# Second layer's down products of a fused attention and two-layer kernel: block products in sets of seven for 2048 of the 2304 tokens, with two scratch copies of weight sums

### Which function is being tuned?

```python
# q, k, v: (4, 8, 576, 64); attn: w1 (1, 32), b1 (32), w2 (32, 8); 2304 tokens, model width 512
scores = q @ k.T / sqrt(64)                                   # per batch and head, 576x576
x = log1p(abs(i - j)) / log1p(max(i, 1))                      # i the query's position, j the key's
scores += (maximum(x[..., None] @ w1 + b1, 0) @ w2)[head]     # position bias
attn = exp(scores - max(scores)); attn /= attn.sum(-1) + 1e-9
x = (attn @ v) as (2304, 512)
h = maximum(maximum(x @ moe_w1, x @ moe_w2), x @ moe_w3)      # 512 -> 768
y = h @ moe_w_out                                             # 768 -> 512
gate = 1 / (1 + exp(-(y @ moe2_w_gate)))                      # 512 -> 1536
g = gate * (y @ moe2_w_val)
out = g @ moe2_w_out                                          # 1536 -> 512, the second down product
```

### What was edited?

The second down product is made in another order. Its 2304 tokens are taken as 9 groups of 256 (`Last.SET`), its contraction as 2 halves of 6 blocks (`Last.PAIRS`) and its 512 output columns as 2 halves of 256.

- Group 0 is plain: four results, each of two block products (`block_product`: 6 blocks x 3 matmuls of 128x128 by 256 columns), 144 matmuls in all. Groups 1 to 8 have the set of seven block products each, 126 matmuls a group. In all 1152 matmuls of 256 columns stand for 648 of 512.
- The four sums of g's blocks are made by VectorE in each group (`a_set_sums`), and seven blocks are split instead of four. The results of a set are put together from banks by VectorE (`u2_of`, `v_of`, `c22_of`, `c12_of`, `c21_of`) and ScalarE (`p1_of`, `c11_of`).
- The four sums of the weights' blocks are made in steps 2 to 7 of the twelve steps of the up products, a pair of contraction blocks a step: loaded, summed by GpSimd, split by ScalarE and VectorE and stored to a new scratch in memory (`scratch_t`). At the end they are loaded again, split as they are (`load_sum`, 2 x 768 KB for each of four). The weights' blocks themselves (`load_b`, 768 KB for each of four) are split in the last step and just behind it.
- g is loaded with 128 tokens a row, for each group in three transfers (768, 384 and 384 KB).
- In `PositionBias` the tiles ahead of number `ONE` (18) get their whole row of back + ahead - 1 columns written by the matmuls, mirrored part and all, in up to three pieces, and one flush instruction copies it, where two did.

```diff
@@ -128,17 +129,22 @@
     def pieces(self, t):
-        w = self.width(t)
-        return (w,) if w <= self.BANK else (w // 2, w // 2)
+        if t >= self.ONE:
+            return [(slice(0, self.width(t)), slice(0, self.width(t)))]
+        ahead, back = self.reach(t)
+        end = back + ahead - 1
+        cuts = sorted({0, back, end} | ({self.BANK} if end > self.BANK else set()))
+        return [(slice(c0, c1), slice(back - 1 - c0, back - 1 - c1 if c1 < back else None, -1) if c0 < back else
+                 slice(c0 - back + 1, c1 - back + 1)) for c0, c1 in zip(cuts, cuts[1:])]
     def column(self, of, t, v):
         return of[:, self.ORDER[t] * 4 + v:self.ORDER[t] * 4 + v + 1]
-    def acc(self, t, piece):
-        assert t < self.PRE or piece == 0
-        if t < self.PRE:
-            return self.pairs[t % self.ACCS][:, piece]
-        return self.pairs[2 + t % 2][:, 0] if t < self.ONE else self.one
+    def acc(self, t):
+        if t >= self.ONE:
+            return self.one
+        return self.pairs[t % self.ACCS if t < self.PRE else 2 + t % 2].rearrange("p a c -> p (a c)")
     def on_vector(self, t):
         return t % 3 == 1 if t < self.PRE else t % 6 in (1, 3) and t >= self.PRE + 4
@@ -155,21 +161,16 @@
         ahead, back = self.reach(t)
         w, invr = self.width(t), self.invr[:, self.ORDER[t]:self.ORDER[t] + 1]
+        acc, out = self.acc(t), self.outb[t % self.OUTS]
+        if t < self.ONE:
+            return engine_op(out[:, 0:back + ahead - 1], acc[:, 0:back + ahead - 1], invr, self.head_c[:, 0:1])
         last = None
         for n, step in ((back, -1), (ahead, 1)):
             d0 = 0 if n == w else 1
             at = 0 if step < 0 else back - 1 + d0
-            dst = self.outb[t % self.OUTS][:, at:at + n - d0]
-            if n == w and len(self.pieces(t)) == 2:
-                pair = self.pairs[t % self.ACCS]
-                dst = dst.rearrange("p (a c) -> p a c", a=2)
-                src = pair[:, ::step, n // 2 - 1::-1] if step < 0 else pair[:, :, 0:n // 2]
-            else:
-                assert n <= self.pieces(t)[0]
-                acc = self.acc(t, 0)
-                src = acc[:, n - 1:(d0 - 1 if d0 else None):-1] if step < 0 else acc[:, d0:n]
-            last = engine_op(dst, src, invr, self.head_c[:, 0:1])
+            src = acc[:, n - 1:(d0 - 1 if d0 else None):-1] if step < 0 else acc[:, d0:n]
+            last = engine_op(out[:, at:at + n - d0], src, invr, self.head_c[:, 0:1])
         return last
     def sync_start(self, sp):
@@ -265,11 +266,11 @@
             pe.wait_ge(self.const_ready, 1)
         pe.wait_ge(self.max_done, self.VEC * (t + 1))
         pe.wait_ge(self.relu_done, (4 - self.VEC) * (t + 1))
-        for piece, n in enumerate(self.pieces(t)):
+        for to, of in self.pieces(t):
             for v in range(4):
-                last = self.nc.tensor.matmul(self.acc(t, piece)[self.BLK * v:self.BLK * v + self.BLK, 0:n], self.heads,
-                                             self.unit[t % 2][v][:, n * piece:n * piece + n], start=True, stop=True)
+                last = self.nc.tensor.matmul(self.acc(t)[self.BLK * v:self.BLK * v + self.BLK, to], self.heads,
+                                             self.unit[t % 2][v][:, of], start=True, stop=True)
         last.then_inc(self.summed, 1)
...
+class Last:
+    PAIRS = 6
+    SET = 2 * P
+    SUMS = (5, 1, 6, 4)
+    B_HIGHS = (0, 2, 7, 3)
+    B_LOWS = (0, 2, 7, 3)
+    FIRST = ((0,), (1,), (3,), (2,))
+    OTHERS = ((0, 1), (2,), (3, 4), (5, 6))
...
+        self.p1_done, self.u2_done, self.v_done = sem("p1_done"), sem("u2_done"), sem("v_done")
...
+    def prod_to(self, k, n):
+        return n + 1 if k == 0 else 7 * k - 2 + n
+    def all_of(self, k):
+        return self.prod_to(k, 6 if k else 3)
+    def groups(self, k):
+        return self.OTHERS if k else self.FIRST
+    def parts_to(self, k, group):
+        return [(n, g) for n in range(k + 1) for g in self.groups(n)].index((k, group)) + 1
+    def block(self, k, x):
+        if k == 0:
+            return self.first_raw[:, x]
+        if k < 3:
+            return self.a_sums[k % 2][:, 5 if x == 3 else x]
+        return self.a_raw[x // 2][:, x % 2]
+    def source(self, k, group):
+        own = slice(group[0], group[-1] + 1)
+        if k == 0:
+            return self.first_raw[:, own]
+        if k < 3 or group[0] > 2:
+            return self.a_sums[k % 2][:, own]
+        return self.a_raw[1][:, 0:1] if group == (2,) else self.a_raw[0][:]
+    def high(self, k, group):
+        return (self.a_hi[k % 2] if k else self.first_hi)[:, group[0]:group[-1] + 1]
+    def low(self, k, group):
+        return (self.a_lo[k % 2] if k else self.first_lo)[:, group[0]:group[-1] + 1]
+    def load_pair(self, sp, p):
+        if p:
+            sp.wait_ge(self.t_stored, 32 * p)
+        sp.dma_start(self.t_raw[:].rearrange("q (h n) c -> q h (n c)", h=2), self.w_pair[p]).then_inc(self.t_loaded, 16)
+    def store_pair(self, sp, p):
+        sp.wait_ge(self.t_low, p + 1)
+        sp.dma_start(self.t_dram[0, p], self.t_hi[:].bitcast(F32)).then_inc(self.t_stored, 16)
+        sp.dma_start(self.t_dram[1, p], self.t_lo[:].bitcast(F32)).then_inc(self.t_stored, 16)
+    def load_sum(self, sp, x):
+        for part, to in enumerate((self.b_hi, self.b_lo)):
+            sp.dma_start(to[x][:].bitcast(F32), self.t_dram[part].rearrange("p q x c -> x q p c")[self.SUMS.index(x)]).then_inc(self.b_loaded[x], 16)
+    def load_b(self, sp, x):
+        h, n = {0: (0, 0), 7: (0, 1), 2: (1, 0), 3: (1, 1)}[x]
+        sp.dma_start(self.b_raw[x][:], self.w_in[h, n]).then_inc(self.b_loaded[x], 16)
+    def load_a(self, sp, k):
+        to = self.first_raw[:, 0:2] if k == 0 else self.a_sums[k % 2][:, 0:2] if k < 3 else self.a_raw[0][:]
+        t, done = self.SET * k, self.a_loaded[k % 2]
+        sp.dma_start(flat(to), self.g_in[:, 0:2 * self.PAIRS, t:t + P]).then_inc(done, 16)
+        sp.dma_start(self.block(k, 3), self.g_in[:, 0:self.PAIRS, t + P:t + 2 * P]).then_inc(done, 16)
+        sp.dma_start(self.block(k, 2), self.g_in[:, self.PAIRS:2 * self.PAIRS, t + P:t + 2 * P]).then_inc(done, 16)
+    def wait_loaded(self, eng, k):
+        eng.wait_ge(self.a_loaded[k % 2], 48 * (k // 2 + 1))
+    def wait_raw_free(self, sp, k):
+        sp.wait_ge(self.a_sum, 4 * k)
+        sp.wait_ge(self.a_low, self.parts_to(k, (2,)))
+    def pair_sums(self, pool, p):
+        op = self.nc.gpsimd.tensor_tensor
+        b11, b12, b21, b22 = (self.t_raw[:, x] for x in range(4))
+        pool.wait_ge(self.t_loaded, 16 * (p + 1))
+        op(b22, b22, b12, ALU.subtract).then_inc(self.t_sum, 1)
+        pool.wait_ge(self.t_sum, 4 * p + 1)
+        op(b12, b12, b11, ALU.subtract).then_inc(self.t_sum, 1)
+        pool.wait_ge(self.t_sum, 4 * p + 2)
+        op(b11, b22, b11, ALU.add).then_inc(self.t_sum, 1)
+        pool.wait_ge(self.t_sum, 4 * p + 3)
+        op(b21, b21, b11, ALU.subtract).then_inc(self.t_sum, 1)
+    def pair_high(self, act, p):
+        act.wait_ge(self.t_sum, 4 * p + 4)
+        wait(act, self.t_stored, 32 * p)
+        self.nc.scalar.copy(self.t_hi[:], self.t_raw[:]).then_inc(self.t_high, 1)
+    def pair_low(self, dve, p):
+        dve.wait_ge(self.t_high, p + 1)
+        self.nc.vector.tensor_tensor(self.t_lo[:], self.t_raw[:], self.t_hi[:].bitcast(F32), ALU.subtract).then_inc(self.t_low, 1)
+    def b_make_high(self, act, x):
+        act.wait_ge(self.b_loaded[x], self.b_base[x] + 16)
+        self.nc.scalar.copy(self.b_hi[x][:], self.b_raw[x][:]).then_inc(self.b_high, 1)
+    def b_make_low(self, dve, x):
+        dve.wait_ge(self.b_high, self.B_HIGHS.index(x) + 1)
+        self.nc.vector.tensor_tensor(self.b_lo[x][:], self.b_raw[x][:], self.b_hi[x][:].bitcast(F32),
+                                     ALU.subtract).then_inc(self.b_low, 1)
+    def wait_b(self, pe, x):
+        if x in self.B_LOWS:
+            pe.wait_ge(self.b_low, self.B_LOWS.index(x) + 1)
+        else:
+            pe.wait_ge(self.b_loaded[x], self.b_base[x] + 32)
+    def a_set_sums(self, dve, k, first, last):
+        op = self.nc.vector.tensor_tensor
+        a11, a12, a22, a21 = (self.block(k, x) for x in range(4))
+        s1, s2, s3, s4 = (self.a_sums[k % 2][:, 3 + x] for x in range(4))
+        for n in range(first, last):
+            if n == 0:
+                self.wait_loaded(dve, k)
+                if k > 2:
+                    dve.wait_ge(self.prod, self.all_of(k - 2))
+                op(s1, a21, a22, ALU.add).then_inc(self.a_sum, 1)
+            elif n == 1:
+                dve.wait_ge(self.a_sum, 4 * k - 3)
+                op(s2, s1, a11, ALU.subtract).then_inc(self.a_sum, 1)
+            elif n == 2:
+                dve.wait_ge(self.a_sum, 4 * k - 3)
+                op(s3, a11, a21, ALU.subtract).then_inc(self.a_sum, 1)
+            else:
+                dve.wait_ge(self.a_sum, 4 * k - 2)
+                op(s4, a12, s2, ALU.subtract).then_inc(self.a_sum, 1)
```

(283 more changed lines are left out.)

90 lines of the change are left out of this document (64 added, 26 removed).

### What does the profiler show before the change?

How to read it: one execution, slowest core, us unless ns; L and a number is a source line. 1 busy time by engine, 2 the same in 40 slices (tenths; PEclk the granted TensorE clock), 3 DMA queues, 4 the chain that set the end, 5 groups by cost and what they waited for, 6 DMA issues and landing times.

```text
span 1001.1 us, 21689 instructions
## 1 busy us (share of the span) xinstructions
PE 962.4 (96%) x8662; PEld 866.9 (87%) x8662; DVE 646.2 (65%) x1456; ACT 448.6 (45%) x1055; POOL 227.7 (23%) x349
## 2 busy tenths in 40 slices
PE   5789999999999999999999999999999999999998
PEld 2347888788779999999999999999999999788886
DVE  7997677876778875867847567576766658512110
ACT  6898888878774211112235552423233233413110
POOL 0134656556576301110010041211111110000000
PEclk9999999999999999999999999999999999999999
DMA  4875546453131031121342212231312108534320
GB/s 144 309 235 152 182 161 196 131 147 111 52 107 47 23 116 33 36 92 64 107 149 74 72 49 86 88 112 50 114 48 91 72 26 294 179 111 142 113 87 32
DMA packets 80756, 110.94 MB, mean 111 GB/s; under 512 B 7696, under 2 KB 49296, under 8 KB 80656
## 3 DMA queue, kind: packets, MB, share of 16 engines
q1 hardware_dynamic: 80656, 109.56, 34.0%
HBM read 67.97 MB, written 41.56 MB: 109 GB/s over the span
## 4 chain that ended last, share of the span: by engine, by line
PE 84%; DVE 10%; issue 2%; ACT 2%; POOL 1%; DMA 1%; DVEq 0%; SPq 0%; POOLq 0%; ACTq 0%
PE bank L1677 45%; PE bank L1714 15%; PE at_score L689 8%; PE at_out L713 6%; PE bank L1697 6%; DVE at_prob L522 4%; DVE pb_unit L220 2%; PE at_turn_lower L650 2%; PE at_score L271 1%; ACT bias_out L246 1%; PE pb_acc L271 1%; DVE t_lo L895 1%; DVE at_prob_rem L522 1%; PE at_score L682 1%; DMA h_raw<-scratch_h 1%
## 5 line engine op out<-in xcount | busy, mean ns | idle before, releaser
L1677 PE MATMUL bank<-t_hi,u_hi 128*128 128x288 f32 x1176 | 346.3, 294 | 2.6 <-DVE u_v L1329 1.7
L1677 PE MATMUL bank<-t_hi,u_lo 128*128 128x288 f32 x1176 | 346.9, 295 | 0.0
L1677 PE MATMUL bank<-t_lo,u_hi 128*128 128x288 f32 x1176 | 346.6, 295 | 0.0
L1677 PEld LDWEIGHTS bank<-t_hi,u_hi 128*128 128x128 f32 x1176 | 220.9, 188 | 4.2 <-DVE u_v L1329 2.4
L1677 PEld LDWEIGHTS bank<-t_lo,u_hi 128*128 128x128 f32 x1176 | 221.0, 188 | 0.0
L1677 PEld LDWEIGHTS bank<-t_hi,u_lo 128*128 128x128 f32 x1176 | 221.0, 188 | 0.0
L1517 ACT COPY u_p<-bank 128x288 f32<-128x288 f32 x84 | 33.2, 395 | 232.1 <-PE bank L1677 232.1
L522 DVE CUSTOM_DVE_ANT_0 at_prob<-at_score,ai_bias 128x576 f32<-128x576 f32 x128 | 91.8, 755 | 44.0 <-PE at_score L689 42.3
L492 POOL TENSOR_SCALAR at_prob<-at_prob,at_rinv 128x576 f32<-128x576 f32 x128 | 94.3, 749 | 89.4 <-DVE at_rinv L530 89.4
L577 ACT ACTIVATE at_prob<-at_prob,at_low 128x576 f32<-128x576 f32 x128 | 98.5, 774 | 0.0
L713 PE MATMUL at_out<-at_pt,ai_qkv 128*64 128x128 f32 (+1 forms) x1600 | 96.8, 267 | 0.5 <-ACT at_xo L597 0.5
(11 more groups left out here) (107 smaller groups left out, 1643.6 us busy)
## 6 DMA issues: line engine op xcount, KB each, us to landing
scratch_g<-u_r SPq DMA_DIRECT2D x24, 576.0 KB, 2.9
g_raw<-scratch_g SPq DMA_DIRECT2D x8, 1536.0 KB, 6.8
scratch_bias<-bias_out SPq DMA_DIRECT2D x36, 295.5 KB, 4.6
ai_qkv<-in_qkv SPq DMA_DIRECT2D x16, 608.0 KB, 5.5
scratch_h<-u_r SPq DMA_DIRECT2D x12, 576.0 KB, 3.1
h_raw<-scratch_h SPq DMA_DIRECT2D x8, 864.0 KB, 4.8
ai_qkv<-in_qkv SPq DMA_DIRECT2D x16, 320.0 KB, 5.1
ai_bias<-scratch_bias SPq DMA_DIRECT2D x16, 288.0 KB, 2.8
```

Of the source, the lines that this page charges most:

```text
L1677: last = nc.tensor.matmul(to, w[:, weight, kt], t[c][:, act, kt], start=(k < 4 and kt == 0 and s == 0), stop=(kt == 1 and s == 2), skip_gr ...
```

### What were the times without the change?

| | |
|---|---|
| time, median of 3 | 1002.9 us (1002.47 to 1003.33) |
| the profiled execution: time, span | 1002.91 us, 1001.1 us |
| PE (TensorE matmul) busy | 962.4 us, 96% of the span |
| PEld (weight load) busy | 866.9 us, 87% |
| DVE (VectorE) busy | 646.2 us, 65% |
| ACT (ScalarE) busy | 448.6 us, 45% |
| POOL (GpSimd) busy | 227.7 us, 23% |
| granted TensorE clock | 1.0 of full speed |
| DMA | 110.94 MB, mean 111 GB/s |

### What was expected?

TensorE was taken to set the time where the change acts, with time going by columns. The terms gave 1002.9 - 15.5 + 3.5 = 990.9 us; the prediction was 990.5 us, range 986 to 1000.

### Did it help?

The kernel needs nearly the same time, 0.36% less.

The changed kernel takes 999.8 us (median of 6 runs, 997.7 to 1000.3) against 1003.1 us (median of 6) for the kernel before: ratio 0.9964, 95% interval 0.9953 to 0.9974. That is 3.3 us less, where the forecast of 990.5 us was 12.4 us less than the 1002.9 us it started from.

What follows compares the result with a forecast made beforehand.

Steps and rivals of the forecast that it cites:

- TensorE's time goes by columns: Down products: matmuls of 256 columns need 116 to 118 ns, 1152 of them 134 to 136 us, 15.5 us less.
- a weight load might not hide behind 256 columns: Down products: each matmul keeps 132 ns, 1152 take 152.4 us, kernel 1008 us; strongest way to slower, chance of slower 0.09.
- the queue of reloaded sums and g: Start of the down products: reloaded weight sums and three groups of g, some 8 MB, queue together, costing 2 us.
- close a loop as long as a set: Later sets: g, asked for after 7 us of VectorE's work, lands 6.8 us later or more; loop 14 to 16, cost 1 us.
- the sums of the weights go to engines with room: Up steps: other engines have room for the weight sums while TensorE stays full; cost 0.5 us.
- the position bias comes out about even: Position bias: a flush instruction traded for more matmul columns, about even, 0.5 us less at best.
- the entry into the down products: Start of the down products: waits as before for a low part of 0.87 us, perhaps 0.5 us longer.

Runs made afterwards that it cites:

- a slower variant: Changed kernel with the split of the weight sums in steps 2 to 7 moved from behind a step's fourth set to behind its third: 1001.9 us, ratio 0.9989.

### Why the forecast of 12.4 us less came out as 3.3 us less

**The main cause.** The block products themselves saved most of what they should: their 1152 matmuls take 136.1 us, first to last, where nothing makes them wait, against 149.9 us for the 648 before. The change added work around them that stopped TensorE in two places, for 11.5 us in all, of which the forecast had 3.5 us.

- In the down products 7.0 us were lost in the first set of seven. The reloaded weight sums (two transfers of 768 KB each) stood in the transfer queue ahead of the last store of g, and the load of g for the third group of 256 tokens waits for that store. The store took 10.2 us to land, g was there at 877.6 us, and VectorE and ScalarE, which work in a fixed order, stood before it with the reading of the banks queued behind them. TensorE idled for 5.2 us, and then the granted clock was 0.5 for 3.4 us, which cost about 1.5 us more. With the store moved ahead of one weight sum, the load of g ahead of another and nothing else changed, g was there at 872.6 us, these waits were gone and the kernel took 995.7 us instead of 999.8 us.
- In the up products 4.5 us were lost. VectorE's low part of a pair of weight sums stood at the end of a step. Without it, with all transfers and the other engines' parts in place, the up products took 267.7 us instead of 271.9 us (267.2 us before the change), and the kernel 992.2 us instead of 995.7 us.

These 8.0 us beyond the forecast and 1.7 us that the matmuls themselves saved less than forecast make up the difference; the other terms were off by 0.3 us each, the other way.

**Step by step.**

- *That TensorE's time goes by columns, 116 to 118 ns for a matmul of 256 columns, 15.5 us less.* Nearly right. The interval is 118 ns, 0.461 ns a column where 288 and 512 columns had 0.459 and 0.453, the upper end of what was forecast, where the 15.5 us take the middle; the saving is 13.8 us, 1.7 us short.
- *That a weight load might not hide behind 256 columns, with 1008 us.* It didn't come. Loads last 188 to 191 ns in the records at 256 columns as at 512, and the interval is 118 ns all the same, where the 288 columns have 132 ns and the 512 had 232 ns. The time of a load in the records doesn't say how often one can be had.
- *That the queue of reloaded sums and g would cost 2 us at the start of the down products.* This term failed: the place was right, but the first set lost 7.0 us. The forecast took the bytes and let most of them overlap with the work. Its some 8 MB were too few: the four reloaded sums are 6 MB (8 transfers of 768 KB) and three groups of g 4.5 MB, and 10.6 MB moved from 848 to 880 us, with the engines of the queue busy all the time. Above all it did not follow the order: which transfer waits for which other, what stands in between, and which engine then stands before the last one with other work behind. It also had no term for the clock, which a stop of TensorE can bring with it.
- *That g would be asked for when 7 us of a set's work are done and close a loop as long as a set, 1 us over the later sets.* The loop is there, but it cost nothing: the seven later sets take 14.9 to 15.0 us, 126 matmuls at 118 ns. When the banks of the first set were read ahead of the late g, that set lost only 0.4 us, but the next lost 4.6 us, since the next load of g is asked for behind the late one's low parts. So this loop handed a late load on, and was not felt when the loads were on time.
- *That the sums of the weights go to engines with room, 0.5 us.* This step failed too, and by its reasoning: it cost 4.5 us. VectorE was busy for 160 of 240 us in the up products before, so there was room as a mean; there was too little at the end of an odd step. There the set ends with products with the gate, GpSimd begins the sums of the next weights, and both slow each other: two of VectorE's products take 1.70 us instead of 0.82 us, as they did before the change, which left about 0.8 us of room ahead of v, the sum that VectorE makes from a bank before a later product may be added onto it (an estimate: ready 3.2 us into a step, due 4.0 us into it). The low part of 1024 elements takes 1.75 us there, while it took 1.22 us in a run in which GpSimd rested. v then comes 0.9 us late for the product that is added onto its bank; by the same estimate it would have come 0.4 us late even at 1.22 us. With the low parts of the odd steps put behind the first set of the next step instead, steps 4, 6 and 8 took 22.25 us, as before the change, instead of 23.3 us, and the up products 268.6 us. The Trainium skill, page "SBUF — State Buffer", section "SBUF: two separate sides", says that VectorE and GpSimd share a pair of ports, and that an instruction of VectorE with two inputs there, or one of GpSimd, holds it to its end while the other is blocked. This case's trace agrees in kind, with 1.75 against 1.22 us for the same instruction; no run separates the ports from other causes.
- *That the position bias comes out about even, 0.5 us less at best.* The second layer's up products start 0.8 us earlier in the profiled execution (578.8 against 579.6 us). In the other kernels with this part they started at 578.3 to 579.4 us. This part was not run alone.
- *That the entry into the down products costs 0.5 us.* It cost 0.2 us.

**What was left over.** With g ahead of the weight sums, and the low parts off the odd steps' ends, the kernel took 994.05 us with all its work, and TensorE then had a stop of 2.8 us (the interval between two matmuls) for one reloaded weight sum and 1.5 us of loss at half clock behind it. With 1.5 MB of reloads (the low parts of two weight sums) left out as well, it took 989.4 us with no such wait. So from 848 to 880 us the transfers are too many in this order; whether another order of all of them would do stays open. That 989.4 us lies near the forecast's 990.5 us is in part luck: it comes from no loss in the queue, where the forecast had 3 us, 13.8 us saved by the matmuls, where it had 15.5 us, and 1.4 us lost in the up products, where it had 0.5 us.

Not settled: why the clock falls in some executions and not in others. It was below 1.0 in five of the six runs of the changed kernel, and the sixth, at 1.0, was the fastest (997.7 us). A kernel with stops of 1.4 and 3.2 us in one set had it in two of four runs, and so had the one without low parts, with a stop of 2.1 us: 993.5 us in the two with the lower clock, 990.7 and 991.0 us in the other two.

### What carries over to other kernels?

When an algorithm with fewer matmuls asks for more data, list the transfers around its start in the order of issue, and for each its wait, the buffer that it waits for and the engine that will stand before it. Put first what another transfer or an in-order engine waits for, and bulk that is needed later behind it. An engine's mean room says nothing of a place: read its timeline between the two instructions where new work goes, see what a neighbour that slows it does there (here GpSimd), and what the next matmul group waits for.

### What did the runs show of the hardware?

- A matmul of 256 columns of fp32r comes every 118 ns, one of 288 every 132 ns, one of 512 every 231 ns (medians of the intervals), with a weight load of 128x128 for each, whose mean time in the records is 188 to 191 ns in all three. At a granted clock of 0.5 one of 256 columns comes every 213 ns, 1.8 times 118 ns and not twice.
- Behind two stops of 2.2 and 3.2 us (intervals between two matmuls) within 8 us, the granted clock was 0.5 for 3.4 us, and so it was behind a single stop of 2.8 us; around stops of 3.2 and 1.6 us in a slower variant it was 0.5 for 10.2 us, some of it while TensorE still stood. In other profiled executions it stayed at 1.0 behind a stop of 1.4 us, behind one of 2.1 us, and behind two of 1.4 and 3.2 us within 7 us, so the length of a stop alone does not decide it.
- The same VectorE subtraction of 128x1024 elements takes 1.22 us alone and 1.56 to 1.76 us beside GpSimd's sums, and those take 1.59 and 1.73 us instead of 0.73 us.
- With the queue full, 768 KB of weight sums took 7 to 11 us from issue to landing and a 576 KB store 8 to 10 us, at some 330 GB/s over the stretch; the same kind of store took 2.9 us (median) elsewhere.
